# One branch tree per expert, rewritten with its 17 size bodies laid out flat, in a kernel of delta-rule attention and two mixture-of-experts layers

**Profile.** One profiled execution on the slowest core, in us unless ns is written; L12 is line 12 of the kernel. 1 busy time (PEld: TensorE's weight loads), 2 busy tenths in 40 slices (PEclk: granted clock), 3 DMA queues, 4 the chain that ended last, 5 costly groups with the idle time before them and its releaser, 6 DMA issues.

```text
span 846.8 us, 12044 instructions
## 1 busy us (share of the span) xinstructions
PE 545.6 (64%) x4836; PEld 496.1 (59%) x4836; DVE 262.8 (31%) x641; ACT 192.7 (23%) x482; POOL 129.6 (15%) x139
## 2 busy tenths in 40 slices
PE   4716799799990457291928384655195778494883
PEld 4616788688990447281828374554195447394783
DVE  2896996993213002030302021112211011010120
ACT  3833544114120111120302021112012111021131
POOL 5862432000013000101010000102001000001012
PEclk9855555555555587785959596877598798797997
DMA  9989000400313850505142322400628032510000
GB/s 229 242 294 327 1 3 3 149 2 5 147 39 133 326 178 5 193 13 184 35 160 80 115 82 88 154 17 25 243 60 294 31 116 74 195 34 20 18 22 16
DMA packets 47611, 92.09 MB, mean 109 GB/s; under 512 B 3990, under 2 KB 38346, under 8 KB 46960
## 3 DMA queue, kind: packets, MB, share of 16 engines
q1 hardware_dynamic: 43632, 82.86, 29.6%
q0 software_dynamic: 3840, 7.14, 2.3%
HBM read 70.96 MB, written 23.76 MB: 112 GB/s over the span
## 4 chain that ended last, share of the span: by engine, by line
PE 51%; issue 26%; DVE 16%; DMA 2%; ACT 1%; POOL 1%; SPq 1%; POOLq 0%; DVEq 0%; ACTq 0%
PE bank L721 20%; PE bank L743 16%; DVE arena_lane L1102 3%; PE bank L503 2%; PE bank L670 2%; PE bank L688 2%; DVE arena_lane L1116 2%; DVE arena_lane L1130 2%; DVE lane_m L1104 2%; PE bank L451 1%; PE bank L437 1%; PE bank L528 1%; PE bank L467 1%; DVE SU L1172 1%; PE bank L759 1%
## 5 line engine op out<-in xcount | busy, mean ns | idle before, releaser
L721 PE MATMUL bank<-arena_kv,arena_w 128*128 128x192 f32 (+5 forms) x768 | 170.2, 386 | 191.4 <-issue 191.4
L721 PEld LDWEIGHTS bank<-arena_kv,arena_w 128*128 128x128 f32 x768 | 149.8, 224 | 205.4 <-issue 196.6
L1435 DVE TENSOR_SCALAR arena_kv<-bank 128x384 f32<-128x384 f32 x64 | 35.7, 558 | 383.9 <-PE bank L721 383.9
L743 PE MATMUL bank<-arena_kv,arena_w 128*128 128x192 f32 (+5 forms) x768 | 140.2, 336 | 0.0
L743 PEld LDWEIGHTS bank<-arena_kv,arena_w 128*128 128x128 f32 x768 | 124.0, 190 | 6.1
L987 ACT ACTIVATE arena_kv<-bank 128x384 f32<-128x384 f32 x64 | 31.4, 490 | 274.9 <-PE bank L721 274.3
L1639 POOL DMA_INDIRECT slots_b<-XR,slot_i x24 | 23.5, 978 | 302.0 <-ACT XR L800 297.1
L419 PE MATMUL bank<-arena_w 48*64 48x64 f32 (+1 forms) x512 | 44.8, 361 | 21.7 <-ACT arena_w L800 14.2
L800 ACT ACTIVATE arena_kv<-bank 128x384 f32<-128x384 f32 x58 | 27.7, 490 | 132.0 <-PE bank L743 129.1
L1639 POOL DMA_INDIRECT result<-XR,out_i x24 | 23.5, 978 | 220.9 <-ACT XR L800 173.8
L419 PEld LDWEIGHTS bank<-arena_w 48*64 48x64 f32 x512 | 38.6, 217 | 25.3 <-issue 17.2
(11 more groups left out here) (153 smaller groups left out, 545.5 us busy)
## 6 DMA issues: line engine op xcount, KB each, us to landing
arena_w<-in_w1a SPq DMA_DIRECT2D x8, 1536.0 KB, 8.2
arena_w<-in_w2a SPq DMA_DIRECT2D x8, 1536.0 KB, 13.1
arena_w<-in_w1b SPq DMA_DIRECT2D x8, 1536.0 KB, 8.3
arena_w<-in_w2b SPq DMA_DIRECT2D x8, 1536.0 KB, 13.2
slots_a<-zeros SPq DMA_DIRECT2D x8, 582.0 KB, 6.3
slots_b<-zeros SPq DMA_DIRECT2D x8, 582.0 KB, 9.2
XR<-slots_a SPq DMA_DIRECT2D x8, 582.0 KB, 3.8
XR<-slots_b SPq DMA_DIRECT2D x8, 582.0 KB, 4.7
```

The costliest lines, as they stand in the source:

```text
L721: m = e.matmul(bank[f % 2][:, 0:size], w1[:, k, f * P:(f + 1) * P], xT[x % 2][:, k, 0:size], start=(k == 0), stop=(k == DT - 1))
L743: m = e.matmul(bank[2 + d % 2][:, 0:size], w2[:, f, d * P:(d + 1) * P], hT[:, f, 0:size], start=(f == 0), stop=(f == FT - 1))
L1435: e.tensor_scalar(hT[:, f], bank[1][:, 0:SPAN], 0.0, None, ALU.max).then_inc(v_h, 1)
```

**Old kernel.**

| | before |
|---|---|
| median of 3 runs (lowest to highest) | 844.38 us (834.66 to 849.73) |
| the profiled execution | 848.59 us, span 846.8 us |
| TensorE busy | 545.6 us (64%), 4836 matmuls |
| chain that ended last, by engine | PE 51%, issue 26%, DVE 16% |
| mean granted TensorE clock | 0.719 |
| instruction queue q8 | 115 packets, 1.88 MB |

**Task.**

```python
def reference(**kwargs):
    attn_out = _attn_ref(**attn_kwargs)               # q, k, v: (2, 8, 768, 48)
    x = attn_out.transpose(0, 2, 1, 3).reshape(1536, 384)
    x = _moe_ref(x=x, **moe_kwargs)
    return _moe2_ref(x=x, **moe2_kwargs)

def _moe2_ref(x, w_gate, w_output_gate, w1, w2):
    N, D, E, F = (1536, 384, 8, 1024)
    e_idx = np.argmax(x @ w_gate, axis=1)
    ...
    for e in range(E):
        mask = e_idx == e
        h = np.maximum(x[mask] @ w1[e], 0.0)
        ye = h @ w2[e]
        out[mask] = gate_w[mask, None] * eom[mask, e, None] * ye
    return out
```

**Patch.** The nested If and Else are replaced by `by_size`. It writes the same binary search as blocks of their own: at each node one compare-and-branch, the block for "above" right behind it, then the block for "below"; a leaf of the search is a jump to a body. All these blocks stand together, ahead of the first body. Then come the 17 bodies in order of size, each ended by a jump to one common end, where the next expert's search begins. The bodies are the same.

```diff
@@ -618,16 +618,7 @@
                 for x in range(E):
-                    def pick_size(lo, hi):
-                        if lo == hi:
-                            expert(e, w, x, SIZES[lo])
-                            return
-                        mid = (lo + hi) // 2
-                        with e.If_lt(regs[x], SIZES[mid] + 1):
-                            pick_size(lo, mid)
-                        with e.Else():
-                            pick_size(mid + 1, hi)
-                    pick_size(0, len(SIZES) - 1)
+                    by_size(e, f"expert_{w}_{x}", regs[x], lambda size: expert(e, w, x, size))
@@ -703,6 +694,35 @@
+        def by_size(e, name, count, make):
+            only = [mybir.EngineType.PE]
+            leaf = [f"{name}_size{size}" for size in SIZES]
+            end = f"{name}_end"
+
+            def choose(lo, hi):
+                if lo == hi:
+                    e.br(leaf[lo])
+                    return
+                mid = (lo + hi) // 2
+                above = f"{name}_above{mid}_of{lo}_{hi}"
+                below = leaf[lo] if lo == mid else f"{name}_below{mid}_of{lo}_{hi}"
+                e.br_lt(count, SIZES[mid] + 1, on_true=below, on_false=above)
+                with nc.body(above, valid_engines=only):
+                    choose(mid + 1, hi)
+                if lo < mid:
+                    with nc.body(below, valid_engines=only):
+                        choose(lo, mid)
+
+            choose(0, len(SIZES) - 1)
+            for i, size in enumerate(SIZES):
+                with nc.body(leaf[i], valid_engines=only):
+                    make(size)
+                    e.br(end)
+            nc.switch_bb(end)
```

**Predicted.** The prediction took TensorE to bound the expert layers, idle between experts for far jumps. Saving 12 x 5.5 = 66 us less about 6 us for search branches gives 60 us, so 784 us, 8 times in 10 between 752 and 826.

**After the run.** Change in run time: -5.1%.

The changed kernel takes 796.92 us (median of 4 runs, 792.25 to 801.59) against 847.06 us for the kernel before (834.66 to 850.3): the medians are 50.1 us apart. The ratio is 0.9493 with a 95% interval of 0.9352 to 0.9633.

The account below looks back on a forecast made before the run.

Parts of the forecast that it names:

- The main cause: On the way to the bodies, 12 of the 16 experts lose one far jump of two; 60 us net.
- TensorE carries the expert layers, and the gaps follow the way to the body: Between experts TensorE idles only for "issue", 191.4 us in all; an Else jumps over whole bodies, a true comparison falls through.
- 12 x 5.5 = 66 us: Way to the body: sizes 192, 224, 240 and 336, 12 experts, each save one far jump at 5.5 us.
- The price of 5.0 to 6.7 us: Cost of a jump into far code, from gaps of two-jump sizes less 128's 2.64 us, divided by two.
- Exits unchanged: Way out of a body: seems cheap, as 128 leaves five nested ends in 2.64 us; counted as no change.
- 272 keeps its jump, 128 has none: Way to the body: 272 keeps its one far jump, 128 still stands right behind the search.
- Six us given back for taken branches in the search: In the flat search, taken branches cost about 6 us of the 66 us gained.
- the 36 that were counted: Near taken jumps in the searches, about 36; at 2.9 us each they would cost 104 us.
- The way to a slower kernel that the prediction named: In the searches, near taken jumps stall 2.9 us each, 104 us against 66, giving 882 us; slower: 0.08.
- The weight loads have room, because they wait for TensorE: SyncE's weight loads wait for TensorE, 92.8 us in total, not the other way, so the gain lies on the path.

**Why the prediction was right.**

The forecast was 784 us, 60 us less than 844.38, with a range of 752 to 826; measured were 796.92 us. The mechanism and the direction were right; the size of the gain was put too high.

**The main cause** is the one that was forecast: 12 of 16 experts reach their body with one jump into far code where they took two, and each such jump holds TensorE while code is fetched (2.9 to 8.4 us each in the trace before). TensorE's idle time before experts fell from 191.4 to 142.2 us, that is by 49.2 us of the 49.4 us by which the span fell, and the instruction queue moved 100 packets and not 115. With a far jump put back on the way to 13 bodies, and the bodies left in place, the idle time rose to 214.0 us with 124 packets, and the kernel took 854.27 to 873.51 us in four runs. With the same jump inside the code of the search it rose to 147.5 us only, at 800.28 us.

**TensorE carries the expert layers, and the gaps follow the way to the body: right.** From 280 to 840 us of the trace before, TensorE was busy for 347.5 us, ScalarE for 93.0 and VectorE for 86.3, and TensorE's lines with "issue" made 97.6% of the chain that ended last. The comparisons of the nested tree (count, shortest, median and longest in ns, first and last start) show the way, here those before sizes 128, 272, 336 (two lines) and 224 of the second layer, the last without its first one (77 ns); below them is the jump at the end of ten of the bodies:

```profile
L626 PEldq COMPARE_BRANCH  x5: 65/65/82, 632.2 to 632.7; - x5
...
L626 PEldq COMPARE_BRANCH  x4: 65/65/7648, 692.8 to 700.7; - x4
...
L626 PEldq COMPARE_BRANCH  x1: 8352/8352/8352, 647.8 to 647.8; - x1
L626 PEldq COMPARE_BRANCH  x3: 70/70/5111, 656.2 to 661.5; - x3
...
L626 PEldq COMPARE_BRANCH  x3: 65/3328/8207, 728.1 to 736.5; - x3
...
L628 PEldq COMPARE_BRANCH  x10: 3449/6150/7045, 307.3 to 759.0; - x10
```

A true comparison goes on after 65 to 95 ns, and one that leads to an Else takes 2.9 to 8.4 us: none for 128, one for 272, two for 336 and 224. In the one of 272 (692.77 to 700.41 us) and the second of 336 (656.19 to 661.30 us) two packets of code were fetched each.

**The mis-sized term is 12 x 5.5 = 66 us,** 12 jumps saved at 5.5 us each. The 12 gaps lost 47.6 us, 4.0 us each: 27.8 us in the eight of the first layer (126.0 to 98.2 us, with one short stall inside a body counted on each side, 1.29 and 1.90 us), 19.8 us in the four of the second. They fetched 43 packets of code before and 29 after, so a packet saved was worth 3.4 us, and a jump saved one packet in ten gaps and two in only two. The longer search of the flat tree runs in these gaps too, so what they lost stands beside 60 us, the 66 less the 6 given back for it. The price of 5.0 to 6.7 us was made from whole gaps: 2.64 us, the gap of 128, was taken off for exit and search, and the rest was divided by the jumps. Three things were wrong in that.
- The rest held the weights' delay. SyncE issues 3 MB of weights just as a body ends (at 334.64 and 335.05 us, the body's last matmul ending at 336.50); before the third expert of the changed kernel data took 64.5% of the 16 DMA engines' time and code 2.1%. With the loads issued some 4 us into the next body the changed kernel's gaps in the first layer fell from about 13 to about 8 us, without any jump less. Neither kernel of this comparison avoids that part, so it was no part of the gain.
- The rest held code that the change still fetches. With one far jump and no weights in the way 8.44 us still pass before the third expert of the first layer, with three packets, against 5.35 to 6.55 us before 272, 336 and 240 in the second, with two each. The third is that of the exit: the jump at the end of the body before took 3.63 us (L725) with one packet, the jump to the body 4.46 us (L709) with two.
- The jumps were not alike: what counted is the packets that a jump fetched. 192 and 224 lost an Else that skips one body, and one packet each; 336 and 240 lost one that skips four and two bodies, and two packets each. Ten of the 12 jumps were of the short kind. Eight of these gained 3.3 us on average (224: 15.98 to 13.12 and 12.54 to 8.91 us; a 192 of the first layer: 16.79 to 13.21 us; the jump that they lost took 2.89 to 3.51 us in the trace before), 336 and 240 gained 6.0 and 5.6 us. The first experts of the two layers gained 5.4 and 4.6 us for one packet; there data fill the DMA engines for the whole gap after the change (101 and 103% by the profile). Where few or no weights move, the gap comes to about 3 us a packet: before 240, 11.07 us for four and 5.45 us for two, and with the weight loads issued later 5.35 to 6.55 us for two before 336, 272, 224 and 240. Why a short jump fetched one packet less was not shown.

**Exits unchanged: right but for one, by another reason.** The prediction took the exit for cheap because 128 leaves through five nested ends and only 2.64 us pass. But the changed kernel executed just ten instructions more (12054 against 12044), as many as the jumps to a body that its search adds for 192 and 224, ten experts; 13 jumps put back added 13 (12067). That leaves none for the exits: the nested tree executed no more jumps on the way out than the one of the flat tree, 3.28 to 7.05 us long before and 3.29 to 6.75 us after. Nor is the exit free: the gap before a 128 is its cost, for it vanished (2.32 and 1.74 us to none) when the way to the expert before led over an added jump that stood beside the common end. The last exit of the first layer, before work that is no expert's, fell from 6.1 to 2.3 us.

**272 keeps its jump, 128 has none: right.** 272 went from 8.44 to 7.42 us, the three of 128 from 7.45 to 6.85 us in sum.

**Six us given back for taken branches in the search: about right.** 128 takes four near jumps and one to the body right behind; before the first 128 these five took 207 to 255 ns each (L713), where the five true comparisons of the nested tree took 65 to 82. A near jump taken so costs some 0.14 us more (207 against 65 to 70 ns), and the 36 that were counted come to about 5 us, an estimate from these records. The gaps of 128 went from 1.52 to 2.32 us, from 3.29 to 1.74 us (the one behind 240) and from 2.64 to 2.79 us. The way to a slower kernel that the prediction named, near jumps that stall for 2.9 us each, fell with that and with the 800.28 us of the kernel with 13 near jumps more.

**The weight loads have room, because they wait for TensorE: half right.** They wait for TensorE and not TensorE for them (87.0 us after), yet they lengthen the gaps in which they move (before the third expert 13.21 us against 8.44 with the loads later). That was worth nearly as much as the change: with the loads later the changed kernel took 755.64 us in place of 796.92, and the kernel before 791.2 to 805.05 us.

What the small rest is made of, the exit behind the first layer 3.8 us shorter and the experts' first matmuls (L721 before, L741 after) busy 3.7 us longer, was not followed.

**What to carry to other kernels.**

Where an engine picks one of many long pieces of code at run time, put all comparisons together at the head, so that the way in has a single jump into far code; branches within a few dozen instructions were nearly free here (13 more of them: 5.3 us; 0.17 to 0.27 us each where taken). Price such a jump by the packets of code that it fetches, from two gaps that differ in nothing else, the transfers in flight included, and not by dividing a whole gap by its jumps. Then look at what the DMA engines do at that moment: a large load issued just as a body ends delays the fetch of the next one's code, here by 2.1 to 5.6 us in the gaps that the later loads cleared of weights, but for one before a 128.

**What the hardware showed that was not expected.**

- Code competes with data. In the gap before a 192 of the first layer three packets of code were fetched in both cases; with 3.08 MB of weights moving the gap was 13.21 us, with the weight loads issued later 8.44 us.
- The packets of the instruction queue are 1.88 MB / 115 = 16.3 KB each, and a jump into far code costs some of them: 13 such jumps put back cost 24 packets and 71.8 us of idle time.
- Where an added jump stands decides what it costs. The changed kernel had one put on the way to every body but 128's. With these jumps beside the common end of the bodies, idle time rose from 142.2 to 164.5 us, with 99 packets, and three of the 13 gaps grew by 19.3 us together; with them two bodies ahead of it, all 13 gaps grew, to 214.0 us in sum with 124 packets. Code fetched on the way in still served the exit, a whole body later: beside the end, the jump at the end of these 13 bodies took 0.18 to 0.20 us and not 3.29 to 6.75, the gaps of two 128s that follow such a body fell from 2.32 and 1.74 us to none, and that of a 128 behind a 128 stayed (2.79 to 3.17 us).
